# Chunked delta-rule attention: two banks in turns for the solving chain, the first factor turned in even columns, and the orders of all engines redrawn

## Chip, core and metric

The program runs on one core of a Trainium2 chip, in one launch. The metric is the device time of that launch in microseconds, the median of several runs. The engines are named as in the profile: PE is TensorE (PEld its weight loads), DVE VectorE, ACT ScalarE, POOL GpSimd, SP SyncE.

## What is computed

A delta-rule attention is followed by a routed expert layer and a dense layer. Only the attention is touched by the change:

```python
def _attn_ref(q, k, v, beta):            # batch 4, heads 8, seq 768, head dim 48
    k_n = k / (norm(k) + 1e-06)
    state = zeros((B, H, D, D))
    for t in range(S):
        kt, vt, bt = k_n[:, :, t], v[:, :, t], beta[:, :, t, None]
        y[:, :, t] = einsum('bhd,bhde->bhe', q[:, :, t], state)
        v_old = einsum('bhde,bhd->bhe', state, kt)
        state = state + bt[..., None] * einsum('bhd,bhe->bhde', kt, vt - v_old)
    return y
# then x = y as 3072 rows of 384; x = expert layer(x); x = elu(x @ w_in) @ w_out
```

## The kernel before

The sequence is cut into chunks. An item is one of 24 tiles of 128 partitions: two chunks of 64 tokens, of two different sequences, for all 8 heads. Item n and item n + 2 belong to the same pair of sequences; `state` has two pairs of slots and an item uses those of its parity.

For one item the work is this. PE forms the Gram matrices (`gram`), DVE masks and scales them (`mask_pair`, bt_pt), and ACT and POOL split them into two f16 parts (bt_hi by `high_part`, bt_lo by `low_part`). Then the inverse of a unit triangular matrix is built by doubling blocks. Its two factors are x_inv and y_inv. DVE writes the first y (`first_y`, L649) over an identity that POOL has put there (`reset_y`), PE turns it (`turn_first`, L371) and ACT keeps it as x_inv (`first_x`, L549). Then follow levels 0 to 4: PE multiplies (`off_diagonal`, L378) into m_bank, DVE copies under a mask into merge (L656), PE multiplies again into x_bank (`merged_x`, L389, levels 0 to 3) and y_bank (`merged_y`, L400), and ACT copies these back (`keep_x` L553, `keep_y` L557). Each of m_bank, x_bank and y_bank is one PSUM bank that all levels and items use in turn.

With the inverse, the solving chain of the item runs: `keys_by_state` (PE, L414), `residual` (DVE, L665), `half_residual` (ACT, L561), `first_solution` (PE, L426), `keep_solution` (w_0, ACT, L565), `its_image` (PE, L435 and L436) beside `less_first_w` (r_w, POOL, L313), `new_residual` (DVE, L671), `correction` (PE, L442), `solution` (w_1, DVE, L676), `update` (u, POOL, L319), `state_change` (PE, L457) and `new_state` (DVE, L685). `queries_by_state` and `within_chunk` (L465) give the rows of the item. All PE results of the chain lie in hop_bank, one bank.

There is no scheduler. Each engine has a function `body(it)` that lists its steps for the items in flight (n0 is the oldest, n1 the next, and so on), and `each_item` writes it out once per item, so that every engine runs one list in order; semaphores are waited for inside the steps. One pass through `body` is called a step below. The loads go out on SP in a list of their own, in which SQUARE says how many items ahead the keys for the norms are taken.

Of the kernel before, what the change touches and what calls it, by code (L numbers as in the profile page):

```python
# [7 lines left out]
P = 128  # L8
# [10 lines left out]
NT = B * NCH  # L19
# [6 lines left out]
SQUARE = 9  # L26
# [40 lines left out]
def attention(nc, pers, kq_rows, k_tok_in, k_pad_in, v_tok_in, beta_in):  # L67
# [16 lines left out]
    with ctx:  # L84
# [63 lines left out]
        s_yi = sem("y_is_identity")  # L148
        s_y2 = sem("first_y_ready")
# [31 lines left out]
        def flat(ap):  # L181
            return ap.rearrange("p h d -> p (h d)")

# [56 lines left out]
        def _(pool):  # L240
# [81 lines left out]
            def body(it):  # L322
                n0, n1, n3, n4, n7, n8, n9 = it.after(0), it.after(1), it.after(3), it.after(4), it.after(7), it.after(8), it.after(9)
                if n3.exists():
                    reset_y(n3)
                if n1.exists():
                    scale_values(n1)
                if ends_keys(n7):
                    rates(n7.c, 3)
                if n0.exists():  # L330
                    less_first_w(n0)
                    update(n0)
                if ends_keys(n7):
                    rates(n7.c, 6)
                    rates(n7.c, 7)
                if n1.exists():
                    low_part(n1)
                if n4.exists():
                    mask_rate(n4)
                if B <= n9.n < NT:  # L340
                    square_keys(n9)
                if ends_keys(n8):
                    rates(n8.c, 2)
# [4 lines left out]
        def _(pe):  # L348
# [70 lines left out]
            def keys_by_state(it):  # L419
                need(pe, s_st, it.n - 1)  # L420
                times_state(it, 0, hop_bank, True).then_inc(s_ksp, 1)

            def first_solution(it):
# [3 lines left out]
                    hop_bank[:, c], y_inv[:, it.b, h, :], r_16[:, h, :], start=True, stop=True), s_wp)  # L427

            def its_image(it):
# [3 lines left out]
                for h in range(H):  # L433
                    c = slice(D * h, D * h + D)
                    nc.tensor.matmul(hop_bank[:, c], bt_hi[:, it.b, h, :], w_0[:, h, :], start=True, stop=False)  # L435
                    last = nc.tensor.matmul(hop_bank[:, c], bt_lo[:, it.b, h, :], w_0[:, h, :],  # L436
# [3 lines left out]
            def correction(it):  # L440
                pe.wait_ge(s_rc, it.n + 1)
                heads(lambda h, c: nc.tensor.matmul(  # L442
                    hop_bank[:, c], y_inv[:, it.b, h, :], rc_16[:, h, :], start=True, stop=True), s_dwp)
# [6 lines left out]
            def state_change(it):  # L450
                pe.wait_ge(s_u, it.n + 1)
                pe.wait_ge(s_kt[it.b], 16 * (it.c + 1))
                for h in range(H):
                    p, e = h // 2, h % 2
                    for f in range(2):
                        at = D * (NP * f + p)
                        last = nc.tensor.matmul(hop_bank[DP * e:DP * e + D, at:at + D], k_tok[:, it.b, h, f, :],  # L457
# [11 lines left out]
            def body(it):  # L469
                n0, n1, n2, n3, n5 = it.after(0), it.after(1), it.after(2), it.after(3), it.after(5)  # L470
                if n1.exists():
                    freed(pe, s_m[0], n1.after(1))
                    off_diagonal(n1, 4)
                if n2.exists():
                    freed(pe, s_yv[3], n2.after(-1))
                    merged_y(n2, 0)
                if n3.exists():
                    turn_first(n3)
                if n2.exists():
                    freed(pe, s_m[4], n2.after(-1))  # L480
                    off_diagonal(n2, 1)
                if n1.exists():
                    freed(pe, s_yv[0], n1.after(1))
                    merged_y(n1, 4)
                if n0.exists():
                    freed(pe, s_w1, n0)
                    state_change(n0)
                if n2.exists():
                    freed(pe, s_x[0], n2)
# [3 lines left out]
                if n2.exists():  # L493
                    freed(pe, s_m[1], n2)
                    off_diagonal(n2, 2)
                    freed(pe, s_yv[4], n2.after(-1))
                    merged_y(n2, 1)
                if n1.exists():
                    freed(pe, s_st, n1.after(-1))
                    keys_by_state(n1)  # L500
                if n2.exists():
                    freed(pe, s_x[1], n2)
                    merged_x(n2, 2)
                if n1.exists():
                    queries_by_state(n1)
                if n2.exists():
                    freed(pe, s_yv[1], n2)
                    merged_y(n2, 2)
                    freed(pe, s_m[2], n2)
                    off_diagonal(n2, 3)  # L510
                if n1.exists():
                    freed(pe, s_r, n1)
                    first_solution(n1)
                if n3.exists():
                    freed(pe, s_m[3], n3.after(-1))
                    off_diagonal(n3, 0)
                if n2.exists():
                    freed(pe, s_x[2], n2)
                    merged_x(n2, 3)
                if n1.exists():  # L520
                    freed(pe, s_w, n1)
                    its_image(n1)
                if n2.exists():
                    freed(pe, s_yv[2], n2)
                    merged_y(n2, 3)
                if n5.exists():
                    gram(n5)
                if n1.exists():
                    freed(pe, s_rc, n1)
                    correction(n1)  # L530
# [1059 lines left out]
```

## Time and profile before

| | us |
|---|---|
| median of 3 runs (1011.06 to 1015.81) | 1014.53 |
| profiled execution, first to last instruction | 1015.2 |
| attention stage in it (last copy of rows starts at 304.94) | about 305 |
| start of the first, the twenty-first and the last w_1 (L676) | 47.0, 270.26, 299.9 |

The profiled execution has no other time than its span. The rows below come from its trace. Times are from the start of the span. On PE the weight loads (PEld) show when a group of products is issued; the products themselves overlap and end later.

### The profile page before, as it was taken

What the parts mean: (1) busy time and instruction counts of PE and PEld (TensorE: products, weight loads), DVE (VectorE), ACT (ScalarE), POOL (GpSimd) and SP (SyncE); (2) the same over time, 40 slices, a digit from 0 to 9 for tenths busy, and PEclk for the clock granted to TensorE, in tenths of its full rate; (3) what the DMA queues carried; (4) which work ended last, traced back from release to release, by engine and by line L of the source; (5) the groups of instructions that cost most, each with busy time, mean ns of one, the idle gap of its engine ahead of it and who ended that gap; (6) DMA issues with size and microseconds to landing.
All of it is one profiled execution on the core that took longest, in us unless ns stands there. A gap on an engine that the chain in (4) does not pass through costs nothing. (4 is left out here: it accounts for less than half of the span.)

```text
span 1015.2 us, 27398 instructions
## 1 busy us (share of the span) xinstructions
PE 892.6 (88%) x11523; PEld 606.0 (60%) x11523; DVE 565.0 (56%) x998; ACT 561.2 (55%) x1045; POOL 240.1 (24%) x291
## 2 busy tenths in 40 slices
PE   3798898989979206999999999999999999999995
PEld 3688787878865104666766676555555555555553
DVE  7677777777645625666555632544444444444442
ACT  3677677777736414666666643545454454544542
POOL 5476666656531271000000000001001010000101
PEclk9999999999998657999999999999999999999998
DMA  8144333432000267544544400000000000000000
GB/s 307 47 131 125 116 109 120 118 93 84 29 3 1 94 233 265 157 144 149 157 147 146 135 1 2 1 1 32 1 1 33 1 31 0 8 23 0 32 1 31
DMA packets 38108, 78.80 MB, mean 78 GB/s; under 512 B 3816, under 2 KB 26480, under 8 KB 38000
## 3 DMA queue, kind: packets, MB, share of 16 engines
q1 hardware_dynamic: 34928, 67.77, 21.3%
q0 software_dynamic: 3072, 9.45, 2.5%
q8 instruction: 85, 1.39, 0.6%
q14 instruction: 23, 0.19, 0.1%
HBM read 67.76 MB, written 9.45 MB: 76 GB/s over the span
## 5 line engine op out<-in xcount | busy, mean ns | idle before, releaser
L1411 PE MATMUL bankH<-rows_or_y,wd 128*128 128x512 f16 (+1 forms) x864 | 201.8, 379 | 1.7 <-PEq L1050 1.7
L1423 PE MATMUL bankO<-wd,gd_hi 128*128 128x384 f16 x768 | 187.4, 326 | 0.6
L1411 PEld LDWEIGHTS bankH<-rows_or_y,wd 128*128 128x128 f16 x864 | 84.5, 98 | 93.6 <-issue 1.8
L1423 PE MATMUL bankO<-wd,gd_lo 128*128 128x384 f16 x384 | 125.2, 326 | 0.0
L656 DVE CAST_PREDICATED merge<-pair_mask,bankA 128x512 f16<-128x512 uint16 x120 | 85.2, 710 | 51.6 <-PE bankA L378 51.1
L1423 PEld LDWEIGHTS bankO<-wd,gd_hi 128*128 128x128 f16 x768 | 74.6, 98 | 62.1 <-DVE gd_lo L1485 2.8
L1508 POOL DMA_INDIRECT out<-o_rows,dest x24 | 25.7, 1069 | 346.7 <-ACT o_rows L1462 290.4
L1478 DVE SCALAR_TENSOR_TENSOR gd<-hd_exp,hd 128x512 f32<-128x512 f32 x96 | 66.4, 692 | 66.8 <-ACT hd_exp L1448 66.8
L1485 DVE SCALAR_TENSOR_TENSOR gd_lo<-gd,gd_hi 128x512 f16<-128x512 f32 x96 | 66.4, 692 | 64.5 <-ACT gd_hi L1456 64.5
L1456 ACT ACTIVATE gd_hi<-gd 128x512 f16<-128x512 f32 x96 | 60.5, 630 | 69.0 <-DVE gd L1478 68.9
L1202 PE MATMUL bankM<-xs_t,we 128*128 x576 | 95.7, 316 | 1.6 <-DVE xs_t L1324 1.6
L1446 ACT ACTIVATE hd<-bankH 128x512 f32<-128x512 f32 x96 | 57.2, 596 | 71.9 <-PE bankH L1411 71.8
L1213 PE MATMUL bankM<-h_hi,we 128*128 128x352 f16 x384 | 93.7, 312 | 0.0
L1448 ACT ACTIVATE hd_exp<-hd_neg 128x512 f32<-128x512 f32 x96 | 60.4, 629 | 47.8 <-DVE hd_neg L1475 47.8
L553 ACT CAST x_inv<-bankA 128x512 f16<-128x512 f32 x96 | 56.0, 583 | 46.4 <-PE bankA L389 46.4
L557 ACT CAST y_inv<-bankA 128x512 f16<-128x512 f32 x120 | 70.7, 589 | 14.9 <-PE bankA L400 12.8
L1475 DVE TENSOR_SCALAR hd_neg<-hd 128x512 f32<-128x512 f32 x96 | 40.9, 426 | 66.8 <-ACT hd L1446 66.7
L1202 PEld LDWEIGHTS bankM<-xs_t,we 128*128 128x128 f16 x576 | 56.6, 99 | 31.7 <-issue 1.8
L1311 DVE SCALAR_TENSOR_TENSOR we<-stage,we 128x768 f16<-128x768 f32 (+1 forms) x56 | 59.9, 1073 | 20.6 <-ACT we L1260 20.6
L378 PE MATMUL bankA<-x_inv,bt_hi 128*128 128x64 f16 x960 | 50.0, 196 | 20.1 <-DVE merge L656 13.7
L1333 DVE TENSOR_TENSOR h_lo<-h,h_hi 128x352 f16<-128x352 f32 x64 | 33.5, 524 | 50.2 <-ACT h L1284 50.2
L1501 POOL COPY dest<-perm 128x4 int32<-128x4 int32 (+1 forms) x6 | 1.5, 255 | 253.0 <-SPq L1364 244.4
(199 smaller groups left out, 1634.5 us busy)
## 6 DMA issues: line engine op xcount, KB each, us to landing
kq_t<-in_kq_rows SPq DMA_DIRECT2D x24, 512.0 KB, 4.6
stage<-in_moe_w SPq DMA_DIRECT2D x24, 512.0 KB, 3.6
stage<-in_moe_w SPq DMA_DIRECT2D x32, 384.0 KB, 3.6
k_tok<-in_k_pad SPq DMA_DIRECT2D x24, 384.0 KB, 3.5
rows_or_y<-x_sorted SPq DMA_DIRECT2D x12, 385.0 KB, 6.9
k_norm<-in_k_tok SPq DMA_DIRECT2D x24, 192.0 KB, 2.5
v_in<-in_v_tok SPq DMA_DIRECT2D x24, 192.0 KB, 2.5
stage<-in_moe_w_in SPq DMA_DIRECT2D x8, 384.0 KB, 3.2
```

Of the source, the lines that this page charges most:

```text
L557: nc.scalar.copy(half_cols(y_inv[:, it.b], i, True), as_blocks(y_bank[:, :], i)).then_inc(s_yv[i], 1)
L656: nc.vector.copy_predicated(half_cols(merge[:, i], i, False), pair_mask[:, i, :].rearrange("p (n b) -> p n b", b=2 << i).unsqueeze(1) .to_ ...
L1202: last = nc.tensor.matmul(h_bank[m % 2][:, 0:GROUP], we1[:, par, a, c, P * m:P * m + P], xs[b][:, c, :], start=c == a == b == 0, stop=c == ...
L1213: last = nc.tensor.matmul(y_bank[c][:, 0:GROUP], we2[:, par, a, m, P * c:P * c + P], (h_lo if b else h_hi)[:, m % 4, :], start=m == a == b ...
L1311: nc.vector.scalar_tensor_tensor(out=dst[1], in0=src, scalar=SC, in1=dst[0], op0=ALU.mult, op1=ALU.subtract).then_inc(s_lo, 1)
L1411: last = nc.tensor.matmul(h_bank[f % 4][:, :], wd1[:, a, c, P * f:P * f + P], y_t[:, b, c, bass.ds(blk * NB, NB)], start=c == a == b == 0, ...
L1423: last = nc.tensor.matmul(o_bank[s][:, 0:DM], (g_lo if a else g_hi)[:, f % 4, P * s:P * s + P], wd2[:, b, f, :], start=f == a == b == 0, s ...
L1446: nc.scalar.activation(h[:, f % 4], h_bank[f % 4][:, :], ACT.Copy, scale=1 / SC / SC).then_inc(s_h, 1)
L1448: nc.scalar.activation(h_exp[:, f % 4], h_neg[:, f % 4], ACT.Exp).then_inc(s_exp, 1)
L1456: nc.scalar.activation(g_hi[:, f % 4], g_32[:, f % 4], ACT.Copy, scale=SC).then_inc(s_gh, 1)
L1478: nc.vector.scalar_tensor_tensor(out=g_32[:, f % 4], in0=h_exp[:, f % 4], scalar=-1.0, in1=h[:, f % 4], op0=ALU.add, op1=ALU.max).then_inc ...
L1485: nc.vector.scalar_tensor_tensor(out=g_lo[:, f % 4], in0=g_32[:, f % 4], scalar=SC, in1=g_hi[:, f % 4], op0=ALU.mult, op1=ALU.subtract).th ...
```

## The change

It has four parts. First, hop_bank becomes two banks, hop_banks, and item n uses the one of its parity. The second bank is the one that the turned first factor had to itself (turn_bank). Second, `turn_first` is no longer a transposition of 128 columns a head into a bank of its own, but a product with the even columns of the identity, 64 columns a head, into x_bank; `first_x` copies only these to the even columns of x_inv, over an identity that POOL now writes there too (`reset`, called once for y_inv and once for x_inv). Third, the lists of PE, ACT, DVE and POOL are drawn up anew: PE takes 4 items ahead instead of 5, and the waits move with the steps. Fourth, SQUARE goes from 9 to 8.

```diff
-SQUARE = 9
+SQUARE = 8
...
-        m_bank, x_bank, y_bank, hop_bank = bank[0:4]
-        pair_bank, turn_bank, out_bank = bank[4:6], bank[6], bank[7]
-        turn16 = turn_bank[:, :].bitcast(F16)
+        m_bank, x_bank, y_bank = bank[0:3]
+        pair_bank, hop_banks, out_bank = bank[3:5], bank[5:7], bank[7]
...
+        def hop(it):
+
+            return hop_banks[it.n % 2]
...
-            def reset_y(it):
-
-                need(pool, s_dwp, it.n - 3)
-                nc.gpsimd.tensor_copy(y_inv[:, it.b].bitcast(F32),
-                                      ident16[:].bitcast(F32).unsqueeze(1).to_broadcast([P, H, P // 2])).then_inc(s_yi, 1)
+            def reset(it, inv, done):
+
+                need(pool, *((s_dwp, it.n - 3) if inv is y_inv else (s_mp[LV - 1], it.n - 3)))
+                nc.gpsimd.tensor_copy(inv[:, it.b].bitcast(F32),
+                                      ident16[:].bitcast(F32).unsqueeze(1).to_broadcast([P, H, P // 2])).then_inc(done, 1)
...
                 pe.wait_ge(s_y2, it.n + 1)
-                need(pe, s_x2, it.n)
                 for h in range(H):
-                    last = nc.tensor.transpose(turn16[:, P * h:P * h + P], y_inv[:, it.b, h, :], ident16[:])
+                    last = nc.tensor.matmul(x_bank[:, 64 * h:64 * h + 64], y_inv[:, it.b, h, :], ident16[:, 0:P:2],
+                                            start=True, stop=True)
                 last.then_inc(s_xtp, 1)
...
                 act.wait_ge(s_xtp, it.n + 1)
-                nc.scalar.copy(x_inv[:, it.b].rearrange("p h i -> p (h i)"), turn16[:, :]).then_inc(s_x2, 1)
+                act.wait_ge(s_xi, it.n + 1)
+                nc.scalar.copy(x_inv[:, it.b, :, 0:P:2],
+                               x_bank[:, :].rearrange("p (h i) -> p h i", h=H)).then_inc(s_x2, 1)
```

The new list of PE for one step is, in order: off_diagonal(n1, 2), first_solution(n0), keys_by_state(n1), merged_x and merged_y(n1, 2), its_image(n0), off_diagonal(n1, 3), gram(n4), off_diagonal(n2, 0), merged_x(n1, 3), correction(n0), merged_y(n1, 3), merged_x(n2, 0), off_diagonal(n1, 4), queries_by_state(n0), merged_y(n2, 0), turn_first(n3), off_diagonal(n2, 1), state_change(n0), merged_y(n1, 4), merged_x(n2, 1), within_chunk(n0), merged_y(n2, 1).

The new list of DVE: off_diagonal(n1, 2), mask_pair(n3, 0), square_sums, new_residual(n0), off_diagonal(n1, 3), off_diagonal(n2, 0), first_y(n3), solution(n0), off_diagonal(n1, 4), residual(n1), off_diagonal(n2, 1), new_state(n0), mask_pair(n4, 1).

The next two blocks show the same place in the order on PE, in a full step. This is before: the off_diagonal of level 3 (L378), the first product (L426), and the off_diagonal of level 0 of the next item but one (L378 again).

```order
L414 MATMUL bankA<-state,kq_t 64x96 x8
L400 MATMUL bankA<-y_inv,merge 128x64 x8
L378 MATMUL bankA<-x_inv,bt_hi 128x64 x8
L426 MATMUL bankA<-r,y_inv 128x48 x8
L378 MATMUL bankA<-x_inv,bt_hi 128x64 x8
L389 MATMUL bankA<-merge,y_inv 128x64 x8
```

And this is the changed kernel, whose lines are numbered anew (L384 off_diagonal, L367 gram, L395 merged_x, L448 correction, L406 merged_y, L376 turn_first):

```order
L384 MATMUL bankA<-x_inv,bt_hi 128x64 x8
L367 MATMUL bankA<-kq_t 64x128 x16
L384 MATMUL bankA<-x_inv,bt_hi 128x64 x8
L395 MATMUL bankA<-merge,y_inv 128x64 x8
L448 MATMUL bankA<-rc,y_inv 128x48 x8
L406 MATMUL bankA<-y_inv,merge 128x64 x8
L395 MATMUL bankA<-merge,y_inv 128x64 x8
L384 MATMUL bankA<-x_inv,bt_hi 128x64 x8
L420 MATMUL bankA<-state,kq_t 64x96 x8
L406 MATMUL bankA<-y_inv,merge 128x64 x8
L376 MATMUL bankA<-ident,y_inv 128x64 x8
```

Gram has moved between the two off_diagonals, and the turn, now of 64 columns, uses the bank of merged_x behind its level 0.

On POOL, one step before (L313 r_w, L319 u, L306 bt_lo, L284 the mask, L266 key squares, L298 the reset, L291 values):

```order
L313 TENSOR_TENSOR r_w<-r_in,w 128x384
L319 TENSOR_TENSOR u<-w,rate 128x384
L306 TENSOR_TENSOR bt_lo<-bt_pt,bt_hi 64x8x64 x2
L284 TENSOR_TENSOR maskb<-minus_upper,rate 128x8x64
L266 TENSOR_TENSOR k_sq<-k_norm 128x384
L298 COPY y_inv<-ident 128x512
L291 TENSOR_TENSOR v_in<-v_in,size 128x384
```

and in the changed kernel (L317 r_w, L310 bt_lo, L302 the resets, L323 u, L288 the mask):

```order
L317 TENSOR_TENSOR r_w<-r_in,w 128x384
L310 TENSOR_TENSOR bt_lo<-bt_pt,bt_hi 64x8x64 x2
L302 COPY x_inv<-ident 128x512
L323 TENSOR_TENSOR u<-w,rate 128x384
L288 TENSOR_TENSOR maskb<-minus_upper,rate 128x8x64
L302 COPY y_inv<-ident 128x512
```

The two pieces of bt_lo and the new reset of x_inv now stand between r_w and u.

## Rows read from the trace of the kernel before

**Rows 1.** Busy time of each engine in the steady stretch, 47 to 270 us

```profile
47.00:270.00 223.00, 203.03 (x5564) 180.47 (x5561) 169.44 (x293) 166.95 (x304) 144.02 (x173) 1.00 0.35 105
```

**Rows 2.** Timeline of PE's weight loads, one step: start, us, engine, line

```profile
142.13 0.69 PEld L414 LDWEIGHTS bankA<-state,kq_t 128*64 128x64 f32 x16
...
145.52 0.29 PEld L378 LDWEIGHTS bankA<-x_inv,bt_hi 128*128 128x128 f16 x8 [0.69 <-DVE merge L656]
145.75 0.30 PEld L389 LDWEIGHTS bankA<-merge,y_inv 128*128 128x128 f16 x8
...
146.39 0.29 PEld L400 LDWEIGHTS bankA<-y_inv,merge 128*128 128x128 f16 x8
146.74 0.86 PEld L361 LDWEIGHTS bankA<-kq_t 48*64 48x64 f32 x32
147.77 0.27 PEld L442 LDWEIGHTS bankA<-rc,y_inv 128*128 128x128 f16 x8 [0.17 <-issue]
...
148.20 0.30 PEld L378 LDWEIGHTS bankA<-x_inv,bt_hi 128*128 128x128 f16 x8
...
148.67 0.46 PEld L371 LDWEIGHTS bankA<-ident,y_inv 128*128 128x128 f16 x8
149.41 0.29 PEld L378 LDWEIGHTS bankA<-x_inv,bt_hi 128*128 128x128 f16 x8 [0.27 <-DVE merge L656]
...
149.98 0.83 PEld L457 LDWEIGHTS bankA<-u,k_tok 128*48 128x48 f32 x32
...
151.22 1.01 PEld L465 LDWEIGHTS bankA<-u,bt_pt 64*64 64x64 f32 x32
...
152.86 0.45 PEld L414 LDWEIGHTS bankA<-state,kq_t 128*64 128x64 f32 x10
```

**Rows 3.** Waits of PE's weight loads, 47 to 270 us: total, times, longest

```profile
PEld bankA L378 <- DVE merge L656: 18.1, 38, 0.7
```

**Rows 4.** The updates w_1 on DVE: all of them, and the twenty-first in the timeline

```profile
L676 DVE TENSOR_TENSOR w<-w,bankA x24: 553/554/556, 47.0 to 299.9; 128x384 f32<-128x384 f16 x24
270.26 0.55 DVE L676 TENSOR_TENSOR w<-w,bankA 128x384 f32<-128x384 f16 x1
```

**Rows 5.** Instruction groups of POOL, 47 to 270 us: busy, mean ns | idle before

```profile
L306 POOL TENSOR_TENSOR bt_lo<-bt_pt,bt_hi 64x512 f16<-64x512 f32 x40 | 46.2, 1156 | 1.6
L313 POOL TENSOR_TENSOR r_w<-r_in,w 128x384 f32<-128x384 f32 x20 | 18.3, 915 | 29.2 <-ACT w L565 29.2
L319 POOL TENSOR_TENSOR u<-w,rate 128x384 f32<-128x384 f32 x20 | 16.6, 829 | 46.6 <-DVE w L676 46.6
L298 POOL COPY y_inv<-ident 128x512 f32<-128x512 f32 x20 | 12.2, 610 | 0.0
```

**Rows 6.** Instruction groups of ACT in the same stretch

```profile
L553 ACT CAST x_inv<-bankA 128x512 f16<-128x512 f32 x80 | 46.6, 583 | 35.6 <-PE bankA L389 35.6
L545 ACT CAST bt_hi<-bt_pt 64x512 f16<-64x512 f32 x40 | 24.7, 617 | 1.0
L549 ACT COPY x_inv<-bankA 128x1024 f16<-128x1024 f16 x20 | 20.6, 1030 | 0.0
```

**Rows 7.** Timeline of DVE in the step of rows 2

```profile
147.08 0.73 DVE L649 COPY_PREDICATED y_inv<-next_mask,bt_hi 128x512 f16<-128x512 uint16 x1
148.19 0.55 DVE L676 TENSOR_TENSOR w<-w,bankA 128x384 f32<-128x384 f16 x1 [0.37 <-PE bankA L442]
148.66 0.69 DVE L656 CAST_PREDICATED merge<-pair_mask,bankA 128x512 f16<-128x512 uint16 x1
```

**Rows 8.** Timeline of PE's products while the pipeline fills

```profile
36.32 0.61 PE L378 MATMUL bankA<-x_inv,bt_hi 128*128 128x64 f16 x8
...
37.89 0.40 PE L378 MATMUL bankA<-x_inv,bt_hi 128*128 128x64 f16 x8
...
43.35 0.36 PE L426 MATMUL bankA<-r,y_inv 128*128 128x48 f16 x8
```

More of the change, by code:

```diff
@@ L434, in its_image @@
                     c = slice(D * h, D * h + D)
-                    nc.tensor.matmul(hop_bank[:, c], bt_hi[:, it.b, h, :], w_0[:, h, :], start=True, stop=False)
-                    last = nc.tensor.matmul(hop_bank[:, c], bt_lo[:, it.b, h, :], w_0[:, h, :],
+                    nc.tensor.matmul(hop(it)[:, c], bt_hi[:, it.b, h, :], w_0[:, h, :], start=True, stop=False)
+                    last = nc.tensor.matmul(hop(it)[:, c], bt_lo[:, it.b, h, :], w_0[:, h, :],
                                             start=False, stop=True)
@@ L469, in body @@
             def body(it):
-                n0, n1, n2, n3, n5 = it.after(0), it.after(1), it.after(2), it.after(3), it.after(5)
+                n0, n1, n2, n3, n4 = it.after(0), it.after(1), it.after(2), it.after(3), it.after(4)
+                if n1.exists():
+                    freed(pe, s_m[1], n1)
+                    off_diagonal(n1, 2)
+                if n0.exists():
+                    first_solution(n0)
+                if n1.exists():
+                    keys_by_state(n1)
+                    freed(pe, s_x[1], n1)
+                    merged_x(n1, 2)
+                    freed(pe, s_yv[1], n1)
+                    merged_y(n1, 2)
+                if n0.exists():
+                    its_image(n0)
+                if n1.exists():
+                    freed(pe, s_m[2], n1)
+                    off_diagonal(n1, 3)
+                if n4.exists():
+                    gram(n4)
+                if n2.exists():
+                    freed(pe, s_m[3], n2.after(-1))
+                    off_diagonal(n2, 0)
+                if n1.exists():
+                    freed(pe, s_x[2], n1)
+                    merged_x(n1, 3)
+                if n0.exists():
+                    correction(n0)
+                if n1.exists():
+                    freed(pe, s_yv[2], n1)
+                    merged_y(n1, 3)
+                if n2.exists():
+                    freed(pe, s_x[3], n2.after(-1))
+                    merged_x(n2, 0)
                 if n1.exists():
@@ L477, in body @@
                 if n3.exists():
+                    freed(pe, s_x[0], n3.after(-1))
                     turn_first(n3)
@@ L484, in body @@
                     merged_y(n1, 4)
-                if n0.exists():
-                    freed(pe, s_w1, n0)
-                    state_change(n0)
                 if n2.exists():
-                    freed(pe, s_x[0], n2)
+                    freed(pe, s_x2, n2.after(1))
                     merged_x(n2, 1)
@@ L493, in body @@
                 if n2.exists():
-                    freed(pe, s_m[1], n2)
-                    off_diagonal(n2, 2)
                     freed(pe, s_yv[4], n2.after(-1))
                     merged_y(n2, 1)
[L498 to L530, printed above, removed]
-                if n3.exists():
-                    freed(pe, s_x[3], n3.after(-1))
-                    merged_x(n3, 0)
-            each_item(-5, body)
+            each_item(-4, body)
         @block.scalar
@@ L564, in keep_solution @@
                 act.wait_ge(s_wp, it.n + 1)
-                nc.scalar.copy(flat(w_0[:]), hop_bank[:, 0:DM]).then_inc(s_w, 1)
+                need(act, s_w1, it.n)
+                nc.scalar.copy(flat(w_0[:]), hop(it)[:, 0:DM]).then_inc(s_w, 1)
             def keep_rows(it):
@@ L675, in solution @@
                 need(dve, s_u, it.n)
-                nc.vector.tensor_tensor(flat(w_1[:]), flat(w_0[:]), hop_bank[:, 0:DM], ALU.add).then_inc(s_w1, 1)
+                nc.vector.tensor_tensor(flat(w_1[:]), flat(w_0[:]), hop(it)[:, 0:DM], ALU.add).then_inc(s_w1, 1)
             def new_state(it):
```

127 lines of the change are left out of this document (69 added, 58 removed).

## Prediction, made before the changed kernel had been run

> **What bounds the kernel now.** Only the attention stage is edited, so I first asked where its items stand in time. The first update w_1 (L676, one per item) starts at 47.0 us, the twenty-first at 270.26 and the last at 299.9 [rows 4]: 20 steady steps of (270.26 - 47.0) / 20 = 11.16 us, then three shorter ones of 29.67 together. Filling takes 47 us, and about 6 us follow the last update. Everything after that is outside the edit.
>
> Next, which engine is full. Over the steady stretch the weight loads of PE are busy 180.5 of 223 us and its matmuls 203; DVE is busy 169, ACT 167, POOL 144 [rows 1]. PE is the tightest, but nothing is full. So I took one quiet step apart, from one L414 at 142.13 to the same one at 152.86: 10.73 us [rows 2]. In it PE's weight path stands idle three times: 0.69 before L378 at 145.52, 0.17 before L442, 0.27 before L378 at 149.41. That is 1.13 us; the other 9.60 us are work, with its fixed small gaps. Over 20 steps the waits of L378 on the merge copy L656 are 18.1 us in 38 waits [rows 3], so the pattern is general. Two waits of 38 are an off_diagonal that must read what the DVE copy just wrote, with too little other PE work between. The mean step is 0.43 longer than the quiet one (11.16 - 10.73): steps with the extra key-norm work, and short stalls of PE with no releaser.
>
> Why could PE not simply run ahead with the solving chain? Its eight links all go through hop_bank, so keys_by_state of the next item waits until new_state has emptied it (freed on s_st). The item's true predecessor is the item before last, since an item uses state slots by its parity. The serial chain is a constraint of the bank, not of the mathematics.
>
> **The change, part by part.** I walk one new step on PE with durations from the rows, time 0 at off_diagonal(n1, 2). The prices: a group of eight f16 matmuls keeps PE 0.23 (145.52 to 145.75), 0.35 when fp32 work follows (146.39 to 146.74); gram 0.92 (0.86 of loads and the gap); state_change 0.89; within_chunk 1.07 [rows 2]. From a group's first load to its reader's start are 0.46 (148.20 to DVE's 148.66 [rows 2, 7]); a copy that ends lets PE start 0.06 later (148.66 + 0.69 to 149.41 [rows 2, 7]). An ACT copy of 512 columns takes 0.58 [rows 6], a merge on DVE 0.69 [rows 7]. So a level needs 0.46 + 0.58 + 0.06 = 1.10 from merged_x to the off_diagonal that reads it, and 0.46 + 0.69 + 0.06 = 1.21 from off_diagonal to merged_x.
>
> *PE's work.* The turn goes from eight 128-column products to eight of 64 columns: its 0.46 [rows 2] becomes 0.23, like any other 64-column group. The even columns of the identity are read at a stride of two; no row here reads a single-element stride, so the bounds are 0.23 and 0.46. I take 0.23, the nearest rows being the level-0 groups that already read pieces of two elements. All other groups stay, and the fp32 groups still stand one by one between f16 groups: 9.60 - 0.23 = 9.37.
>
> *PE's waits in the new order.* Off_diagonal level 3 waits for x of level 2: merged_x 2 is issued at 1.36, the reader may go at 2.46, and between them are only merged_x, merged_y (0.46) and the image (0.41, which is 145.75 to 146.39 less one group's 0.23 [rows 2]): 0.23 idle. Then gram now stands between off_diagonal 3 and off_diagonal 0: 0.35 + 0.92 = 1.27 against the 1.21 that DVE needs. This is the old 0.69 stall, and it is covered with 0.06 to spare; without gram it would cost 0.9. Merged_x 0 must wait until ACT has emptied x_bank of level 3: 1.10 needed, and merged_x 3, correction and merged_y 3 give 0.66, so 0.44; ACT comes free just then (its queue of x2, rows, y2, and two bt_hi copies of 0.62 [rows 6] ends 0.04 later), so 0.47. Off_diagonal 1 and the rest have work between. Sum of waits 0.70 instead of 1.13; a quiet step 9.37 + 0.70 = **10.07**, against 10.73.
>
> *The chain.* Keys_by_state(n1) now goes at 0.6, on the other bank, ahead of the image of n0, and its residual, half copy and first product have a whole step. From the first product (0.23) w_0 is copied by 1.2, r_w done 2.2 on POOL, image done 2.4, new_residual 3.0, correction 4.2 to 4.5. Then w_1 is behind off_diagonal 3, off_diagonal 0 and first_y in DVE's order, so it runs 5.5 to 6.0; u on POOL 6.1 to 6.9; PE comes to state_change at 7.3. Slack 0.4.
>
> *POOL* gets one more reset (0.61) and loses none: r_w 0.92, two bt_lo pieces of 1.16, two resets, u 0.83 [rows 5]. Bt_lo and the x reset now stand between r_w and u: r_w ends 2.2, bt_lo 4.6, reset 5.2, still before w_1 at 6.0. POOL sums to about 8 of 10 us. *ACT* gets the turned factor as 512 columns instead of 1024: 1.03 [rows 6] to 0.58. Its writing at a stride of one element isn't in the trace; if it kept 1.03, merged_x 1 would go about 0.1 later. *DVE* keeps its instructions; by my walk it ends its list at 10.0 and is needed again at 10.5. *SP*: the key-norm load moves one item, and its wait on the squares is met a step earlier; loads still go out two steps ahead of their use. DVE's and SP's parts cost nothing, under cover of PE's 9.37 of work.
>
> One rule speaks against this order. In the trace first_y (L649, 0.73) never lies beside a POOL instruction; at 147.08 [rows 7] POOL is in its long wait for w_1 ahead of u, 46.6 us over 20 items [rows 5]. In the new order it would start at 4.8 inside the x reset, which ends at 5.2. If the two don't disturb each other the cost is 0; if first_y has to wait, it starts at 5.3, w_1 and off_diagonal 4 end 0.45 later, and PE's off_diagonal 1 and state_change go 0.27 later: 20 x 0.27 = 5.4 us in all. I leave the sum at 0 since nothing here shows a wait, and keep 5.4 as a rival. The Trainium skill (SBUF — State Buffer, "Who interferes with whom") states that a DVE instruction with two SBUF inputs contends with a POOL instruction that reads SBUF, the later one blocking fully. First_y has two, mask and bt_hi, so by that page the 5.4 us would be paid.
>
> **The sum.** Steady: I keep the 0.43 of irregular time, so 10.50 against 11.16: 20 x 0.66 = 13.3 us. Keeping it whole is a choice; part may fall into the new waits.
>
> Filling: PE is at the slow one of its two levels, 1.2 GHz, there: the same group takes 0.61 at 36.32 and 0.40 at 37.89 [rows 8]. With the slow durations my walk of the new order has level 4 of item 0 at 35.6 (now 36.32), its last y copy done at 38.7, and the first product at 39.8, since keys_by_state has run long before; now it starts at 43.35 [rows 8]. But w_1 follows later in the step (5.2 after the first product, not 3.6), so w_1(0) starts at 45.0: 2.0 us.
>
> Last three steps: the first lacks gram, which only exposes its cover (10.0); in the next, without off_diagonal 0 and first_y ahead of it on DVE, w_1 goes 1.2 earlier (8.6); the last has only item 23's own chain behind the final merges (7.0). 25.6 against 29.67: 4.1 us.
>
> Together 13.3 + 2.0 + 4.1 = 19.4 us. Against the profiled span of 1015.2 this is 995.8; the median of the runs, 1014.53, is 0.7 lower than that span, so I predict **995.5**.
>
> **Rivals.**
> *A, better still.* The irregular 0.43 vanishes into the waits of 0.70: step 10.07, another 8.6 us, 986.5. For it: PE will idle at fixed places that could absorb a late DVE. Against: a stall of PE itself adds wherever it has no slack, 9.37 of 10.07 us.
> *B, first_y is held by POOL.* As worked out, 995.5 + 5.4 = 1001.
> *C, the wait moves.* The cover by gram is only 0.06. If DVE gets to off_diagonal 3 late by 0.8 us in every step, the old stall before off_diagonal 0 is back and larger: 0.74 a step, 14.8 us over 20, 1010. For it: new_residual and the key-norm work stand ahead of it on DVE, whose list has just 0.5 us of slack per step. Against: by my walk new_residual ends at 3.0, just as off_diagonal 3 may start, so only something irregular makes it late.
> *D, slower: the ring through POOL.* u, state_change, merged_y 4, merged_x 1, within_chunk, merged_y 1, y copy, w copy, r_w, two bt_lo, reset, and u again is a closed ring over one step, which the old order didn't have, as bt_lo came behind u: 0.90 + 0.89 + 0.23 + 0.35 + 1.07 + 0.46 + 0.48 + 0.55 + 0.92 + 2.45 + 0.57 = 8.9 us. It decides above 10.1. The kernel is slower once it passes 11.0 (10.73, and the 6.1 us won at the ends spread over 20 steps), so only if its POOL part of 4.8 us grows by 2.1. At one half more the quiet step is 11.3, which loses 20 x 0.57 - 6.1 = 5 us and with the ends' gain gone too 11: about 1022. For it: POOL's two bt_lo pieces are its longest work and stand in the ring. Against: 0.9 us lie between the reset's end and w_1, and nothing in the rows says that POOL's instructions grow.
>
> **How the numbers follow.** The likeliest case 0.60 (its own range 989 to 1001), A 0.12, B 0.15, C 0.08, D 0.05. To hold 8 in 10 I reach from A's side to B's with the bounds of the turn (0.23 a step, 4.6 us): **984 to 1006**. About 5 us, 0.5%, is what a measurement can tell from no change. Faster by more: the first, A and B, 0.87; within: C, 0.08; slower: D, 0.05.
>
> **What the changed profile would show.** The updates w_1 from 45 on, 10.5 apart, last near 280; the waits of off_diagonal on merge, 18.1 us now, mostly gone, and in their place waits on ACT's x copies before off_diagonal 3 (0.2) and merged_x 0 (0.5); turn groups of 0.3 in loads; ACT's first_x at 0.58; u waiting only for w_1, about 0.9 after the reset; first_y at 0.73 and not later than its input. Wrong it would be if POOL has no idle time before u, if first_y lasts over 1 us, or if an x copy at a stride costs over 1 us.

## The result, and the profile after

The changed kernel takes 1007.15 us in the median of 6 runs (1003.23 to 1009.02), the kernel before in the same runs 1015.17. The ratio is 0.9908, with a 95% interval of 0.9885 to 0.9931: faster by 0.9%, 8 to 9 us. A second comparison on another occasion gave 0.9914 (0.9886 to 0.9943). I had forecast 995.5 and a range of 984 to 1006. The direction was right, the gain came out at less than half, and the time lies outside the range.

The profiled execution has a span of 1004.5 us against 1015.2. Where the difference arises is told by w_1, now on L685 (compare [rows 4]): all of them, then the twenty-first in the timeline of DVE.

```profile
L685 DVE TENSOR_TENSOR w<-w,bankA x24: 526/539/556, 45.4 to 290.4; 128x384 f32<-128x384 f16 x24
264.80 0.55 DVE L685 TENSOR_TENSOR w<-w,bankA 128x384 f32<-128x384 f16 x1
```

| piece | before | forecast | measured |
|---|---|---|---|
| first w_1 | 47.0 | 45.0 | 45.4 |
| 20 steady steps, each | 11.16 | 10.50 | 10.97 |
| last three steps together | 29.67 | 25.6 | 25.6 |
| last w_1 | 299.9 | 280.6 | 290.4 |

So the two ends came out near the forecast. Of the miss of 9.8 us at the last w_1, 9.4 lie in the steady steps, 0.47 in each. (The first w_1 isn't a sharp number: in the second profile of the same kernel it stood at 46.76, while the mean step was 10.958.)

Here is one step from PE's weight loads in the changed kernel, to be laid beside [rows 2]: start, duration, engine, line.

```profile
145.29 0.29 PEld L395 LDWEIGHTS bankA<-merge,y_inv 128*128 128x128 f16 x8 [0.36 <-ACT x_inv L557]
...
146.90 0.30 PEld L376 LDWEIGHTS bankA<-ident,y_inv 128*128 128x128 f16 x8
147.13 0.31 PEld L384 LDWEIGHTS bankA<-x_inv,bt_hi 128*128 128x128 f16 x8
...
152.83 0.30 PEld L384 LDWEIGHTS bankA<-x_inv,bt_hi 128*128 128x128 f16 x8 [0.17 <-issue]
153.18 0.86 PEld L367 LDWEIGHTS bankA<-kq_t 48*64 48x64 f32 x32
154.22 0.29 PEld L384 LDWEIGHTS bankA<-x_inv,bt_hi 128*128 128x128 f16 x8 [0.17 <-DVE merge L662]
...
155.54 0.30 PEld L395 LDWEIGHTS bankA<-merge,y_inv 128*128 128x128 f16 x8 [0.36 <-ACT x_inv L557]
```

From one merged_x of level 0 to the next are 10.25 us. The narrow turn L376 takes 0.23 to the next group, as it should. The off_diagonal wait of 0.69 is gone; gram covers it. The forecast waits are there: before off_diagonal 3 (152.83) and before merged_x 0 (155.54). What is new to me is the 0.17 behind gram at 154.22: the same gap that I had seen before L442 in [rows 2], and had counted among the waits that a better order would remove.

The step before it, however, took 10.93, and shows what a quiet step doesn't:

```profile
142.00 0.43 PEld L367 LDWEIGHTS bankA<-kq_t 48*64 48x64 f32 x16
143.37 0.43 PEld L367 LDWEIGHTS bankA<-kq_t 48*64 48x64 f32 x16 [0.94 <-issue]
```

In the middle of gram's 32 products, which wait for nothing among themselves, PE stands still for 0.94 us. Over 47 to 270 us the waits of PE's weight loads add up so (compare [rows 3]); "issue" is time without a releaser:

```profile
PEld bankA L395 <- ACT x_inv L557: 7.3, 20, 0.4
PEld bankA L384 <- issue: 6.7, 24, 1.3
PEld bankA L384 <- DVE merge L662: 5.5, 16, 0.9
PEld bankA L395 <- issue: 3.5, 18, 0.5
PEld bankA L367 <- issue: 3.1, 4, 1.1
```

The waits on merge have gone from 18.1 us to 5.5. Taking only pauses of 0.25 us and more without a releaser, I count 15 of them with 10.1 us in the changed kernel, and 11 with 7.3 us before. The busy times (compare [rows 1]) hardly differ, since the stretch holds only one item more or less:

```profile
47.00:270.00 223.00, 204.68 (x5684) 181.51 (x5680) 171.76 (x296) 163.03 (x310) 155.62 (x193) 1.00 0.36 109
```

POOL and ACT, compare [rows 5] and [rows 6]: POOL's prices are unchanged, u still waits only for w_1 (1.5 us an item), and ACT's copy of the turned factor takes 768 ns, not the 580 that I took, for its stride of one element.

```profile
L310 POOL TENSOR_TENSOR bt_lo<-bt_pt,bt_hi 64x512 f16<-64x512 f32 x40 | 46.2, 1154 | 1.6
L323 POOL TENSOR_TENSOR u<-w,rate 128x384 f32<-128x384 f32 x20 | 16.6, 829 | 30.8 <-DVE w L685 30.8
L552 ACT CAST x_inv<-bankA 128x512 f16<-128x512 f32 x21 | 16.1, 768 | 0.0
```

One more difference meets the eye in the DMA's busy share. This is the stretch from 47 to 270 us in 40 slices of 5.6 us, half a step each; first the kernel before, then the changed one.

```profile
DMA  2525252525252514352616042525042524131211
```

```profile
DMA  7070707061617070707070606060606060503110
```

The bytes of a step are the same. But residual(n + 1) now runs before state_change(n), so SP's wait for it is long over when its turn comes, and the loads of keys, norm keys and values go out in one burst behind state_change, next to that of queries and keys: nearly all bytes of a step move in one half of it.

### The profile page after: what moved, and what is told of

Read it like the earlier page. It is cut to its first block and busy times, and to the rows that moved or that the text cites. A ratio compares the mean times of both kernels' runs of the same rounds, so it can differ in the third digit from the quotient of the medians.

```text
span 1004.5 us, 27492 instructions
## 1 busy us (share of the span) xinstructions
PE 884.8 (88%) x11523; PEld 598.1 (60%) x11523; DVE 567.9 (57%) x998; ACT 552.3 (55%) x1045; POOL 254.3 (25%) x315
## 5 line engine op out<-in xcount | busy, mean ns | idle before, releaser
L1517 POOL DMA_INDIRECT out<-o_rows,dest x24 | 25.6, 1069 | 346.0 <-ACT o_rows L1471 289.7
L1222 PE MATMUL bankM<-h_lo,we 128*128 128x352 f16 x192 | 60.0, 313 | 0.0
```

Source lines behind the costliest of these rows:

```text
L1222: last = nc.tensor.matmul(y_bank[c][:, 0:GROUP], we2[:, par, a, m, P * c:P * c + P], (h_lo if b else h_hi)[:, m % 4, :], start=m == a == b ...
```

## The experiments

Each was timed beside the kernel before on the same chip; the medians of the kernel before in those comparisons were 1013.83 to 1016.00, so the ratio tells more than the median. The step is that of the w_1 in the profile, (twenty-first - first) / 20; "pauses" are those of PE of 0.25 us and more without a releaser, from 47 to 270 us. The three kernels that leave loads out compute other results, and only their step and pauses can be compared.

| kernel | median us | ratio to before (95%) | step | pauses us |
|---|---|---|---|---|
| before | 1014.53 | 1 | 11.165 | 7.3 |
| changed | 1007.15 | 0.9908 (0.9885 to 0.9931) | 10.970 | 10.1 |
| changed, again | 1006.89 | 0.9914 (0.9886 to 0.9943) | 10.958 | 11.4 |
| e1_no_loads | 984.88 | 0.9734 (0.9698 to 0.9770) | 10.456 | 0.9 |
| b1_before_no_loads | 1000.86 | 0.9854 (0.9821 to 0.9887) | 10.903 | 2.1 |
| b2_banks_old_order | 1016.68 | 1.0023 (1.0002 to 1.0044) | 11.165 | 6.3 |
| e2_spread_loads | 1003.81 | 0.9891 (0.9861 to 0.9921) | 10.818 | 8.5 |
| e3_mask_later | 1006.07 | 0.9935 (0.9909 to 0.9960) | 10.851 | 10.6, of which 3.6 are another wait |
| e4_full_turn | 1008.35 | 0.9934 (0.9907 to 0.9961) | 10.950 | 7.1 |
| e6_norm_ops | 1007.70 | 0.9925 (0.9900 to 0.9949) | 10.897 | 11.0 |
| e7_norm_ops_spread | 1002.44 | 0.9890 (0.9853 to 0.9926) | 10.742 | 8.9 |
| e7 again (t_norm_ops_spread) | 1002.96 | 0.9889 (0.9860 to 0.9918) | 10.846 | 9.2 |
| e8_finer_spread (e6 and finer loads) | 998.14 | 0.9834 (0.9804 to 0.9864) | 10.573 | 5.7 |
| e9_no_kq_load (one run) | 994.82 | | 10.649 | 3.9 |

The two profiles of e7 differ by 0.10 in the step; differences of that size between single profiles mean little.

**e1_no_loads.** The question was what the pauses are.

```diff
-                if it.n >= 0 and nxt.exists():
-                    sp.wait_ge(s_r, it.n + 1)
-                    load_v(nxt)
...
-                pe.wait_ge(s_kq[it.n % KQ], 16 * (it.n // KQ + 1))
+                pe.wait_ge(s_kq[it.n % KQ], 16)
```

> The changed kernel without any load inside the attention stage: queries and keys, key tokens, values and norm keys are loaded for the first items only and then used again, so the results after the first items are not the reference's. In the changed kernel's trace, between 47 and 270 us, PE stands still in the middle of a run of instructions 16 times for 10.5 us (0.39 to 1.27 us each) with no releaser shown, and SP now issues its loads in one burst a step. Theory F (PE's instruction stream is fetched late when it has to share the DMA engines with the loads): these stalls nearly vanish, the mean step falls from 10.97 to about 10.45, about 10 us off the changed kernel's 1004.5 span. Rival G (the stalls belong to the instruction stream itself, whatever else the DMA engines do): they stay at 0.5 us a step, the step stays at 10.9 or more, and the time moves by less than 2 us.

Measured: a step of 10.456, where theory F said about 10.45. The rows are its w_1, and all its waits without a releaser; the first two are the two fixed gaps of a step (L374 is off_diagonal, L385 merged_x).

```profile
L675 DVE TENSOR_TENSOR w<-w,bankA x24: 527/537/556, 45.6 to 280.4; 128x384 f32<-128x384 f16 x24
PEld bankA L374 <- issue: 4.3, 21, 0.2
PEld bankA L385 <- issue: 3.7, 19, 0.5
PEld bankA L396 <- issue: 0.3, 1, 0.3
```

The last w_1 is 10.0 us earlier than in the changed kernel. The whole time falls by more, 22 us; the later stages get other data and so route other rows (1152 instead of 1296 of the expert layer's first products), and that part says nothing. G is out.

The packets of the DMA queue q8, whose kind is "instruction", show what the pauses wait for. This is its line over 47 to 270 us in the changed kernel: packets, MB, share of the 16 engines.

```profile
q8 instruction: 46, 0.75, 1.3%
```

PE goes through 11,758 instructions in that stretch by the trace, 45.9 times 256, so there is one packet of 16 KB for each 256 instructions of PE. If PE's instructions are counted off by 256 from the start of the trace, all 15 pauses lie at the 193rd or 194th of 256, and each ends 1.23 to 1.46 us after the end of a q8 packet. The one at 84.70, for example, follows the packet of 82.37 to 83.30. Over all 14 traces 150 of the 154 pauses of the table are of this kind (1.20 to 1.61 us behind a packet); the other four are in e3_mask_later and explained there. The packets themselves last as long with loads as without (1.04 us in the mean, 1.07 in e1_no_loads). What the loads lengthen is the time before a packet starts: 2.18 us in the mean from PE's first instruction of one piece to the start of the next packet, against 1.62 in e1_no_loads.

**b1_before_no_loads.** The same edit on the kernel before.

> The kernel before without any load inside the attention stage, as in e1_no_loads (data of the first items used again, so the results are not the reference's). Its mean step was 11.16 us and its stalls of PE without a releaser 7.3 us in 20 steps. Theory (loads cost both orders time, the new one more, as it has fewer waits in which a late instruction stream is hidden): the stalls vanish and the mean step falls to about 10.8, by less than the 0.51 of the changed kernel; without loads the redrawn orders are then worth about 0.35 a step against 0.19 with them. Rival (the loads cost the new order alone): the step stays above 11.0.

```profile
L666 DVE TENSOR_TENSOR w<-w,bankA x24: 553/554/555, 46.6 to 296.6; 128x384 f32<-128x384 f16 x24
```

Its step is 10.903. (Its last w_1 isn't comparable: over 285 to 296 us its granted clock is 0.69, against 1.00 over the last step of the kernel before.) So the loads cost the old order 0.26 in a step and the new one 0.51. Without loads the new order is worth 0.446 in a step, with them 0.195. That is more than the 0.35 expected, in the same direction, and the difference of 0.25 is the larger half of the 0.47 missing in a step.

**b2_banks_old_order.** What do the banks and the turn bring by themselves?

```diff
+                    freed(pe, s_x[0], n3.after(-1))
                     turn_first(n3)
...
-                    freed(pe, s_x[0], n2)
+                    freed(pe, s_x2, n2.after(1))
                     merged_x(n2, 1)
...
-                    freed(pe, s_st, n1.after(-1))
                     keys_by_state(n1)
```

> The kernel before in its own order on all engines, with the two banks for the solving chain and the turn in even columns in merged_x's bank (POOL resets x_inv right behind y_inv). Computes the same. Theory (the order of the lists is what gains; a second bank does nothing while keys_by_state stands behind state_change in PE's list, and the narrower turn only lengthens the wait of the off_diagonal behind it): step 11.1 to 11.2, within 2 us of the kernel before. Rival (the banks free the chain): step below 10.95.

Nothing: the step is 11.165 again, quiet steps take 10.73 as before, and the whole time is 0.2% longer, if it differs at all. The old list has keys_by_state behind state_change, so the second bank is never used early. The turn is shorter but must now wait for x_bank (L375 is the turn, L383 off_diagonal):

```profile
148.55 0.29 PEld L375 LDWEIGHTS bankA<-ident,y_inv 128*128 128x128 f16 x8 [0.33 <-ACT x_inv L560]
148.89 0.29 PEld L383 LDWEIGHTS bankA<-x_inv,bt_hi 128*128 128x128 f16 x8
```

A wait of 0.33 ahead of the turn took the place of the 0.27 behind it. The two parts make the new lists possible; the lists make the gain.

**e4_full_turn.** The turn's width in the new order.

```diff
-                    last = nc.tensor.matmul(x_bank[:, 64 * h:64 * h + 64], y_inv[:, it.b, h, :], ident16[:, 0:P:2],
-                                            start=True, stop=True)
+                    last = nc.tensor.transpose(x16[:, P * h:P * h + P], y_inv[:, it.b, h, :], ident16[:])
```

> The changed kernel with the first factor turned in all its 128 columns, as before, but in merged_x's bank, so that ACT copies 1024 half-width columns and POOL doesn't reset x_inv. Computes the same. Theory (the turn's width lies on PE's path): PE has 0.23 more a step, 20 steps and the filling make 4.6 to 5 us slower than the changed kernel, and ACT's copy is 1.03 instead of 0.77. Rival (the turn is hidden by a wait that follows it, or ACT's strided copy eats the gain): less than 1.5 us slower.

Quiet steps take 10.44 to 10.47 instead of 10.27 to 10.30, so the turn's other columns cost 0.17 to 0.19 on the path, where the theory has 0.23. But the mean step, 10.950, is no longer than the changed kernel's, as 3 us fewer pauses fell into this run. In the whole time, ratios of 0.9934 and 0.9908 with overlapping intervals, the 4.6 to 5 us are not shown. A change of PE's list also moves where the pauses fall.

**e3_mask_later.** A wait that I had overlooked: mask_pair(n4, 1) overwrites bt_pt of the item whose within_chunk reads it, and stands in DVE's list ahead of the merge copy of level 2.

```diff
                 if n3.exists():
+                    mask_pair(n3, 1)
                     mask_pair(n3, 0)
...
-                if n4.exists():
-                    mask_pair(n4, 1)
+                if B <= n9.n < NT:
+                    square_sums(n9)
```

> The changed kernel with one edit to DVE's list: mask_pair of the odd heads goes from the end of a step to behind off_diagonal of level 2 in the next step, and square_sums takes its place at the end, one item later. In the changed kernel this mask_pair waits 16.7 us in 20 steps for within_chunk (it overwrites what that reads), the merge copy of level 2 is queued behind it, and PE waits 0.18 in a step before merged_x of level 2. Theory: that wait goes, a step is 0.18 shorter, 3.6 us in all. Rival: new_residual and off_diagonal of level 3 come later on DVE instead, the wait turns up before off_diagonal of level 0, no gain.

The wait of DVE on within_chunk is gone. But quiet steps stay at 10.28 to 10.30, so it was hardly on the path (most of that 0.18 is the gap of 0.12 that PE leaves behind any such fp32 group). The step of 10.851 is 0.11 shorter, about what two profiles of one kernel differ by, and the time isn't shorter.

The edit also brought a wait of its own. Square_sums now stands ahead of the merge copy of level 2, and in the four steps with key-norm work it waits for POOL's squares; the copy is late and PE waits 0.85 to 0.94 us before merged_x 2. DVE, then PE:

```profile
52.38 0.55 DVE L621 TENSOR_REDUCE norm<-k_sq 128x8 f32<-128x384 f32 x1 [1.49 <-POOL k_sq L270]
53.73 0.30 PEld L395 LDWEIGHTS bankA<-merge,y_inv 128*128 128x128 f16 x8 [0.93 <-issue]
```

These four make 3.6 of the 10.6 us of pauses. The rival was right in that the wait only moves, though to another place than it named.

**e2_spread_loads.** The bursts.

```diff
+                    sp.wait_ge(s_wp, it.n + 2)
+                    load_v(nxt)
...
+                    need(sp, s_rc, it.n + 2)
                     load_norm_keys(keys)
```

> The changed kernel with SP's loads spread over the step again: the values' load waits also for the next item's first product, the norm keys' load for the next item's new residual, so the burst of three loads behind state_change is broken up. Computes the same. Theory F with bursts as the cause: the stalls of PE fall back to the about 8 us of the kernel before, 2 to 3 us faster than the changed kernel. Rival G, or F with the mean traffic as the cause: no change beyond 1 us.

The step falls to 10.818 and the pauses to 8.5 us; the median is 3 us lower, the intervals overlap. This is in the direction of theory F with bursts as the cause, but neither the time nor one step of a single profile shows it. What this run shows well is where a pause happens. Here is the changed kernel, then e2_spread_loads, at the off_diagonal of one item:

```profile
83.21 0.21 PEld L384 LDWEIGHTS bankA<-x_inv,bt_hi 128*128 128x128 f16 x5
84.70 0.14 PEld L384 LDWEIGHTS bankA<-x_inv,bt_hi 128*128 128x128 f16 x3 [1.27 <-issue]
```

```profile
81.29 0.21 PEld L384 LDWEIGHTS bankA<-x_inv,bt_hi 128*128 128x128 f16 x5
82.78 0.14 PEld L384 LDWEIGHTS bankA<-x_inv,bt_hi 128*128 128x128 f16 x3 [1.27 <-issue]
```

Both stop behind the same fifth load. Of the 12 pauses here, 10 sit at an instruction where the changed kernel pauses as well, with other lengths. The place is fixed in the list, and the length depends on the loads: here a piece of the instruction stream arrives late, as the q8 packets under e1_no_loads show.

**e6_norm_ops.** The other irregular time. The rows are DVE, then POOL, in the changed kernel in a step with key-norm work:

```profile
86.67 1.17 DVE L635 TENSOR_SCALAR size<-norm 128x32 f32<-128x32 f32 x1
87.76 0.54 DVE L680 TENSOR_TENSOR rc<-r_w,bankA 128x384 f16<-128x384 f32 x1
```

```profile
86.65 2.38 POOL L310 TENSOR_TENSOR bt_lo<-bt_pt,bt_hi 64x512 f16<-64x512 f32 x2
```

An operation on 32 columns takes 1.17 us, and ends at 87.84, 0.04 after the first of POOL's two pieces (86.65 to 87.80). The other three like it, at 41.41, 130.30 and 174.65, end 0.04 to 0.05 after such a piece too. New_residual and the merge copy behind it are late, and PE waits:

```profile
88.96 0.29 PEld L384 LDWEIGHTS bankA<-x_inv,bt_hi 128*128 128x128 f16 x8 [0.67 <-DVE merge L662]
```

```diff
-                if ends_keys(n7):
-                    rates(n7.c, 4)
                 if n0.exists():
                     new_residual(n0)
...
                     first_y(n3)
+                if ends_keys(n7):
+                    rates(n7.c, 4)
+                if ends_keys(n8):
+                    rates(n8.c, 0)
```

> The changed kernel with two small operations of DVE's key-norm work, the clamp of the sums and the size (32 columns each, SBUF to SBUF), moved from around new_residual and off_diagonal of level 3 to behind first_y, where POOL waits for w_1. Computes the same. In the changed kernel the size operation takes 1090 ns in the median, 174 in the kernel before; it ends when POOL's first piece of bt_lo ends, and off_diagonal of level 0 then waits 0.67 instead of 0.17, in one step of four. Theory (DVE and POOL exclude each other there): back to about 0.17 us each, the 0.67 waits go, 2.5 to 3 us faster than the changed kernel. Rival (these steps are long for another reason): less than 1 us.

The operation's duration, min/median/max, before the change, in the changed kernel and in e6:

```profile
L629 DVE TENSOR_SCALAR size<-norm x6: 173/174/180, 12.3 to 224.2; 128x32 f32<-128x32 f32 x6
```

```profile
L635 DVE TENSOR_SCALAR size<-norm x6: 180/1090/1174, 12.4 to 218.9; 128x32 f32<-128x32 f32 x6
```

```profile
L635 DVE TENSOR_SCALAR size<-norm x6: 155/164/506, 12.3 to 220.6; 128x32 f32<-128x32 f32 x6
```

The mechanism is shown: put where POOL is idle, the same operation is short again (155 to 180 ns five times; the 506 are at 12.26 in the filling, beside a reset on POOL). What it is worth is small, 0.07 in the step against 0.13 to 0.15 expected, and the time doesn't show it.

**e7_norm_ops_spread, and t_after beside t_norm_ops_spread.**

> e6_norm_ops and e2_spread_loads together. Theory (the two costs are separate and add): step about 10.68, 5 to 6 us faster than the changed kernel. Rival (either only moves the wait): no faster than the better of the two.

> The changed kernel again, unedited, to compare the candidates with it on one chip. Expected at 0.990 to 0.992 of the kernel before.

> e7_norm_ops_spread again, unedited, beside the changed kernel on one chip. Theory: 4 to 5 us faster than the changed kernel, ratio to the kernel before 0.986 to 0.988. Rival (the gains of 0.07 and 0.15 a step were chance): the same as the changed kernel.

Steps of 10.742 and 10.846, and 4 us less than the changed kernel in the direct comparison. In both comparisons the ratio is 0.989, and its interval overlaps that of the changed kernel; 0.986 to 0.988 was too hopeful. The two edits add up roughly in the first profile (0.07 + 0.15 against 0.23) and not in the second.

**e9_no_kq_load.**

```diff
-                if it.n >= 0 and rows_of.exists():
-                    sp.wait_ge(s_qs, it.n + 1)
-                    load_kq(rows_of)
```

> The changed kernel without the queries-and-keys loads inside the stage (512 of the 1280 KB of a step; the first six items' rows are used again, so the results are not the reference's); the burst of the other three loads stays. Theory by mean traffic: stalls 40% smaller, about 6 us, step about 10.75. Rival by burst: only the stalls that meet this load go (those in the half step behind queries_by_state), 8 us or more stay.

The pauses fall from 10.1 to 3.9 us and the step to 10.649, though 60% of the bytes and the whole burst of the other three loads remain. That is more than in proportion to the bytes, and against the rival. It doesn't tell bytes from burst, as the DMA's busy share in the full half of a step falls too, from 7 tenths to 4.

**e8_finer_spread.** Spreading should then help without leaving any load out, if it is the burst that counts. This kernel has the edit of e6_norm_ops too, so it is to be compared with e6 and e7.

```diff
+                    sp.wait_ge(s_qs, it.n + 1)
+                    load_kq(rows_of, (0,))
+                    sp.wait_ge(s_dsp, it.n + 1)
+                    load_keys(nxt, (0,))
+                    sp.wait_ge(s_wp, it.n + 2)
+                    load_keys(nxt, (1,))
+                    sp.wait_ge(s_awp, it.n + 2)
+                    load_v(nxt)
+                    sp.wait_ge(s_rc, it.n + 2)
+                    load_kq(rows_of, (1,))
+                    need(sp, s_dwp, it.n + 2)
                     load_norm_keys(keys)
```

> e6_norm_ops with the loads spread finer than in e7_norm_ops_spread: the queries-and-keys load and the key-token load are each split into two halves by heads, and the six loads of a step wait for six different points of it (queries_by_state, state_change, and of the next item the first product, the image, the new residual and the correction). Computes the same. PE's stalls without a releaser were 10.1 us in 20 steps of the changed kernel, 8.9 in e7_norm_ops_spread, at the same instructions. Theory (a piece of the instruction stream comes late when it meets a burst of loads; the burst's size counts): 6 to 7 us of stalls, step about 10.62, 2 us faster than e7_norm_ops_spread. Rival (what counts is that some load is under way, however small): stalls 8.5 us or more, no gain, or a loss from more loads.

```profile
DMA  3534442534435244444343534433443434122100
L692 DVE TENSOR_TENSOR w<-w,bankA x24: 525/539/557, 44.4 to 281.5; 128x384 f32<-128x384 f16 x24
```

The same bytes, now flat over the step, pauses of 5.7 us, a step of 10.573. The time is 998.14 us, ratio 0.9834 (0.9804 to 0.9864), whose interval lies wholly below both of the changed kernel's. It beats both kernels, and is 4 to 5 us better than e7, which has the same norm operations and the coarser spread. Against e6 (10.897 and 11.0 us) the spread loads are worth 0.32 in a step, 6.5 us in 20. With the norm operations it is 9 us less than the changed kernel, about as much as the change itself had brought.

## Why the prediction was wrong

*What bounds the kernel.* Right. PE's list was the tightest, and its waits on the merge copies were what could be won: 18.1 us of them became 5.5.

*PE's work and waits in a quiet step.* Forecast 10.07; measured 10.25 to 10.30. The turn gave 0.17 to 0.19 by e4, not 0.23. The two new waits came at the places forecast and at about their size (0.17 and 0.36 against 0.23 and 0.47). Mis-sized by 0.17 was a wait that is none: the gap between gram and the group behind it. In [rows 2] it stands before L442 and I added it to the 1.13 of waits that the old order had. In the new order another group follows gram, its input is ready (the copy that it waits for ends at 153.98, gram's loads at 154.04), and the gap is there again, at 154.22. It belongs to gram and to the work. With the turn's 0.05 this is 0.2 a step, 4 us.

*The irregular time.* This is the step that failed most: "I keep the 0.43 of irregular time". It isn't a constant of the kernel. It was 11.16 - 10.73 before, of which 0.26 came from the loads (b1_before_no_loads) and 0.17 from the rest; it is 0.69 after (10.97 - 10.28), of which 0.51 come from the loads (e1_no_loads) and 0.18 from the rest. 0.26 a step, 5 us. That the same loads cost the new order twice as much is shown; why is shown in part. The loads' timing counts: with the same bytes, spreading all loads takes the step from 10.90 (e6_norm_ops) to 10.57 (e8_finer_spread). I had written that SP's part costs nothing, having asked only whether the data would arrive in time. That it was the new burst that doubled the cost is likely but not shown: e2_spread_loads breaks it up and gets back 0.15 of the 0.25 that the cost grew by, where two profiles of one kernel differ by up to 0.10. The other part is argued: in the old order PE stood waiting 0.96 us in a step for DVE, and a late piece of the instruction stream that falls there costs nothing; in a list with fewer waits it is paid in full. The traces agree so far: PE came to the first instruction of a piece 2.01 us after its packet in the mean in the old order (2.12 without loads), and 1.63 in the new one (1.97 without); the pauses come where it is 1.2 to 1.6.

*The chain, POOL and the ring.* As forecast: u waits for w_1 alone, 1.5 us an item, so POOL's ring (rival D) never closes. Moving bt_lo ahead of u had another effect than the one I had weighed, though: it put bt_lo beside DVE's key-norm operations.

*The rule on DVE and POOL (rival B).* In the step it was worth next to nothing: first_y starts behind the x reset, or in its last 0.16 us, and lasts 0.72 to 0.77. But in the filling, where it meets bt_lo in full, it lasts twice its 0.73:

```profile
24.18 1.53 DVE L655 COPY_PREDICATED y_inv<-next_mask,bt_hi 128x512 f16<-128x512 uint16 x1
```

and the size operation under e6 ends each time 0.04 to 0.05 us after POOL's instruction. The Trainium skill (SBUF — State Buffer, "Who interferes with whom") states that copies, casts and tensor_scalar operations on DVE can enter modes that take the port pair which DVE shares with POOL, and that whoever issues first holds it for the whole instruction while the other is fully blocked. The trace agrees: 174 ns alone, 1090 in the median when it meets bt_lo. I had applied the rule to the one large operation and not to the small ones.

*Filling and ending.* Forecast 2.0 and 4.1 us, measured 1.6 and 4.0 in this profile. The first varies by over 1 us between executions: eight products of off_diagonal take 0.41 at 34.12 here, and 0.61 at 34.74 in the second profile, the slower level of the clock by their length, though the granted clock reads 1.00 in both. That the last three steps sum to the forecast is luck: they take 9.41, 9.36 and 6.86, where I had 10.0, 8.6 and 7.0. After the last w_1 the last copy of rows starts 3.6 us later, against 5.0 before, but 4.9 in the second profile.

*From the span to the time.* The span was forecast at 995.8 and measured at 1004.5. I took the median of the runs to be 0.7 below the span; it is 2.6 above it here, which is another 3 us of the miss. The sum itself gives 995.1, not the 995.5 that I wrote.

*The rivals.* C, the wait before off_diagonal 0, came in one step of four at 0.67, by the key-norm operations. None of the rivals was the one that happened: the cost of the loads to PE. I had seen such a pause in the rows (short stalls without a releaser, as the text says) and filed it as noise, which kept my range too narrow at the top.

## What to carry to other kernels

Split the mean step from the quiet step before costing a new order, and ask of the difference whether it would stay: here it grew from 0.43 to 0.69 us, 5 us of the 19 forecast. When the lists of the compute engines are redrawn, look at the list of the loads too, not only for whether the data comes in time but for when it is under way; the digits of the DMA's busy share show bursts at a glance. A gap that follows the same kind of instruction each time is part of its price, whatever stands behind it.

## What the runs showed of the hardware that I had not expected

Loads that are hidden by every measure of data (no engine waits for one, and the DMA engines are busy 36% of the time) cost PE 0.26 to 0.51 us in an 11 us step. PE pauses up to 2 us, often in mid-group, with lengths that depend on the loads: 10.1 us in 20 steps with bursts, 5.7 spread (with e6's edit), 0.9 without loads. Each of these pauses is at the start of a piece of 256 of PE's instructions and ends 1.2 to 1.6 us after a 16 KB packet of queue q8. A 32-column operation on DVE can take 1.17 us instead of 0.17 beside a POOL instruction. Behind gram's fp32 weight loads of 48x64 the next f16 weight load starts 0.17 us late, behind other fp32 groups 0.05 to 0.12. An ACT copy that writes every second f16 element takes 768 ns for 512 columns, against 587 for the same copy in blocks of two elements and more.
